# Inner transfers requested by ScalarE in slots 4 to 7, and expert weights loaded in pieces of 1 MB

**Profiler page.** The page is one execution under the profiler, slowest core; times in us unless marked ns, Lnnn a source line. Parts: engine busy times, 40 slices in busy tenths (PEclk is TensorE's granted clock), DMA queues, the critical chain, the costliest instruction groups (busy, mean ns, idle before and its releaser), DMA issues.

```text
span 1035.4 us, 24088 instructions
## 1 busy us (share of the span) xinstructions
PE 986.2 (95%) x7063; PEld 812.7 (78%) x7064; DVE 591.9 (57%) x1178; ACT 403.4 (39%) x732; POOL 250.3 (24%) x457
## 2 busy tenths in 40 slices
PE   7999999999999999999999819999999999999997
PEld 5888888888888888888877618788887877877885
DVE  6887777676676767675557315445454552452631
ACT  6544443444444343443334213334343432432522
POOL 5671312121120212121422201222212222222211
PEclk9999999999999999999999959999999999999999
DMA  9452222222211122210105435546556454454231
GB/s 323 132 182 83 83 83 73 82 82 82 80 65 51 63 82 82 83 54 30 42 32 184 143 114 155 160 114 179 151 163 182 133 162 118 134 165 130 73 92 43
DMA packets 61767, 115.59 MB, mean 112 GB/s; under 512 B 10494, under 2 KB 28542, under 8 KB 61696
## 3 DMA queue, kind: packets, MB, share of 16 engines
q1 hardware_dynamic: 52160, 93.64, 29.5%
q0 software_dynamic: 9248, 20.70, 6.7%
q10 hardware_dynamic: 288, 0.27, 0.1%
HBM read 76.66 MB, written 20.60 MB: 94 GB/s over the span
## 4 chain that ended last, share of the span: by engine, by line
PE 79%; DMA 11%; issue 6%; POOL 1%; POOLq 1%; ACT 1%; DVE 1%; SPq 0%; ACTq 0%; DVEq 0%
PE Y_ps L521 34%; PE H_ps L521 32%; PE X L513 5%; DMA out<-x,slot_rec 4%; DMA slot_rec<-route_table 3%; PE S L513 3%; PE X L668 2%; PE S L652 2%; DMA xg<-x_rows,slot_rec 1%; PE L_ps L639 1%; DMA prob<-x_rows,slot_rec 1%; DMA stage<-in_moe_w_out 1%; PE L_ps L521 1%; POOLq L1579 1%; DMA stage<-in_experts 0%
## 5 line engine op out<-in xcount | busy, mean ns | idle before, releaser
L521 PE MATMUL Y_ps<-wx,dh 128*128 128x512 f32 (+1 forms) x1184 | 379.1, 401 | 30.7 <-issue 30.0
L521 PEld LDWEIGHTS Y_ps<-wx,dh 128*128 128x128 f32 x1184 | 216.1, 190 | 74.2 <-issue 31.6
L521 PE MATMUL H_ps<-wx,xh 128*128 (+1 forms) x960 | 259.4, 392 | 0.4 <-issue 0.2
L521 PE MATMUL Y_ps<-wx,dl 128*128 128x512 f32 (+1 forms) x592 | 232.7, 393 | 0.0
L521 PEld LDWEIGHTS H_ps<-wx,xh 128*128 128x128 f32 x960 | 178.1, 188 | 37.3 <-issue 1.3
L521 PE MATMUL H_ps<-wx,xl 128*128 (+1 forms) x480 | 148.0, 390 | 0.0
L521 PEld LDWEIGHTS Y_ps<-wx,dl 128*128 128x128 f32 x592 | 112.0, 189 | 24.8
L1073 DVE TENSOR_TENSOR wx<-stage,wx (+1 forms) x58 | 70.3, 1224 | 106.4 <-ACT wx L1039 105.4
L1073 DVE TENSOR_TENSOR dl<-spread,dh 128x512 fp32r<-128x512 f32 x70 | 45.2, 686 | 116.2 <-ACT dh L827 116.2
L521 PEld LDWEIGHTS H_ps<-wx,xl 128*128 128x128 f32 x480 | 90.1, 188 | 18.9
L1501 POOL TENSOR_TENSOR var<-sumsq 128x1 f32<-128x1 f32 x36 | 7.2, 201 | 298.9 <-ACT stage L918 298.9
(11 more groups left out here) (220 smaller groups left out, 1274.0 us busy)
## 6 DMA issues: line engine op xcount, KB each, us to landing
stage<-in_experts SPq DMA_DIRECT2D x64, 512.0 KB, 3.6
spread<-turned SPq DMA_DIRECT2D x140, 128.0 KB
stage<-in_q SPq DMA_DIRECT2D x36, 256.0 KB, 3.9
stage<-in_v SPq DMA_DIRECT2D x36, 256.0 KB, 3.6
x_rows<-x SPq DMA_DIRECT2D x36, 256.0 KB, 2.4
stage<-in_k SPq DMA_DIRECT2D x35, 256.0 KB, 4.9
stage<-in_moe_w_out SPq DMA_DIRECT2D x4, 512.0 KB, 7.1
stage<-in_moe_w_in SPq DMA_DIRECT2D x3, 512.0 KB, 6.3
```

Of the source, the lines that this page charges most:

```text
L521: i = pe.matmul(acc[:, c0:c0 + HALF], x[:, kk, :], w(part, kk * cols + c0), start=first and x is hi and part == 0, stop=last and x is lo)
```

**Starting point.**

| what | value |
|---|---|
| median of three executions | 1034.59 us (1028.14 to 1037.64) |
| the profiled execution, its own time | 1037.04 us |
| its span in the profile | 1035.4 us |
| TensorE busy | 986.2 us, 95% of the span |
| VectorE, ScalarE, GpSimd busy | 57%, 39%, 24% |
| PE busy and granted clock, 580 to 600 us | 11.19 of 20 us, 0.86 |
| PE busy and granted clock, 600 to 620 us | 2.76 of 20 us, 0.50 |
| PE busy and granted clock, 640 to 660 us | 20.00 of 20 us, 1.00 |
| weight loads `stage<-in_experts` | 64 of 512 KB, 3.6 us median from issue to landing |
| inner transfers `spread<-turned` | 140 of 128 KB |

**Reference program.**

```python
# x: attention in chunks of 64 over (8, 8, 576, 64), laid out as 4608 rows of 512
h = x @ w_in                                  # 4608 x 1024
solu = h * softmax(h)
x = (layernorm(solu) * g_ln) @ w_out          # 4608 x 512
e_idx = argmax(x @ w_gate, axis=1)            # one of 8 experts for each row
gate_w = softmax(x @ w_gate)[e_idx]
eom = sigmoid(x @ w_output_gate)
for e in range(8):
    mask = e_idx == e
    h = relu(x[mask] @ w1[e])                 # w1: 512 x 1024
    out[mask] = gate_w[mask] * eom[mask, e] * (h @ w2[e])   # w2: 1024 x 512
```

**Change tried.** Three things change. In slots 4 to 7 (`s < QUEUED`) the four inner transfers are requested by ScalarE, behind its copy of the next slot's rows; SyncE requests them from slot 8 on, as before. SyncE's weight loads carry two neighbouring pieces each, 1 MB in all, into two neighbouring places of the ring, so a load waits until both old pieces are split. ScalarE's wait for a piece is counted in pairs.

```diff
+QUEUED = 8
+        def by_act(s):
+            return isinstance(s, int) and s < QUEUED
-        first_raw = [sem(f"first_raw{i}") for i in range(RING - 2)]
+        first_raw = [sem(f"first_raw{i}") for i in range(RING // 2 - 1)]
-        def split_pieces(eng, lo, hi, ready, each, part):
+        def split_pieces(eng, lo, hi, ready, part):
-                    eng.wait_ge(ready, (p + 1) * each)
+                    eng.wait_ge(*ready(p))
 # SyncE
-            def load_raw(p, done):
-                e = sp.value_load(i_act[0:1, bass.ds(p // PIECES, 1)], min_val=0, max_val=NE - 1)
-                row = (e * PIECES + p % PIECES) * P
-                to = stage[:, bass.ds(p % RING, 1), :, :].rearrange("p o l n -> p (o l n)")
-                sp.dma_start(to, experts[bass.ds(row, P), :]).then_inc(done, 16)
+            def load_raw(i, done):
+                e = sp.value_load(i_act[0:1, bass.ds(i // (PIECES // 2), 1)], min_val=0, max_val=NE - 1)
+                row = (e * PIECES + i % (PIECES // 2) * 2) * P
+                to = stage[:, bass.ds(i % (RING // 2) * 2, 2), :, :].rearrange("p o l n -> p o (l n)")
+                sp.dma_start(to, experts[bass.ds(row, 2 * P), :].rearrange("(o p) n -> p o n", o=2)).then_inc(done, 16)
-                if has(0) and not final(has) and not on_array(s):
+                if has(0) and not final(has) and not on_array(s) and not by_act(s):
                     spread_hidden(s)
-                        with sp.Fori(lo, hi) as p:
-                            wait_alone(sp, split, p + 1, passed)
-                            wait_alone(sp, raw_in, (p + RING) * 16, passed)
-                            load_raw(p + RING, raw_in)
-            sp.sem_inc(raw_in, PIECES * 16)
+                        with sp.Fori(lo // 2, hi // 2) as i:
+                            wait_alone(sp, split, i * 2 + 2, passed)
+                            wait_alone(sp, raw_in, (i + RING // 2) * 16, passed)
+                            load_raw(i + RING // 2, raw_in)
+            sp.sem_inc(raw_in, PIECES // 2 * 16)
-            for i in range(RING - 2):
-                load_raw(RING + i, first_raw[i])
-            for i in range(RING - 2):
+            for i in range(RING // 2 - 1):
+                load_raw(RING // 2 + i, first_raw[i])
+            for i in range(RING // 2 - 1):
                 sp.wait_ge(first_raw[i], 16)
                 sp.sem_inc(raw_in, 16)
             sp.wait_ge(slots_set, 1)
-            for i in range(RING - 2, RING):
-                sp.wait_ge(raw_in, (RING + i) * 16)
-                load_raw(RING + i, raw_in)
+            sp.wait_ge(raw_in, (RING - 1) * 16)
+            load_raw(RING - 1, raw_in)
 # ScalarE
+            def spread_hidden(s):
+                wait_alone(act, turned_d, moved(s), passed)
+                wait_alone(act, g1_lo, s, passed)
+                for g in range(4):
+                    act.dma_start(spread[:, g * (FF // 4):(g + 1) * (FF // 4)], turned[g * 32:(g + 1) * 32, :]).then_inc(spread_in, 16)
                 if has(1):
                     rows(s + 1)
+                if has(0) and not final(has) and not on_array(s) and by_act(s):
+                    spread_hidden(s)
-                    split_pieces(act, *mid, raw_in, 16, high)
+                    split_pieces(act, *mid, lambda p: (raw_in, (p // 2 + 1) * 16), high)
-                    split_pieces(act, *end, raw_in, 16, high)
+                    split_pieces(act, *end, lambda p: (raw_in, (p // 2 + 1) * 16), high)
 # VectorE
-                    split_pieces(dve, *mid, split_hi, 1, low)
+                    split_pieces(dve, *mid, lambda p: (split_hi, p + 1), low)
```

More of the change, by code:

```diff
@@ L1453, in slot @@
                 if has(0) or has(1):
-                    split_pieces(dve, *end, split_hi, 1, low)
+                    split_pieces(dve, *end, lambda p: (split_hi, p + 1), low)
             slot_steps(dve, slot, TABLED)
```

**Outcome.** Faster: a run takes 2.8% less time than it did.

The kernel with the change took 1005.7 us (median of four, 1003.36 to 1009.36), the one before 1036.12 us (median of four, 1028.14 to 1039.43). The ratio is 0.972, with a 95% interval of 0.966 to 0.979: 30 us faster. The profiled execution took 1003.36 us, its span is 1001.7 us, 33.7 us shorter than before.

What follows compares the result with a forecast made beforehand. TensorE was taken to bound the second stage at about 11.4 us a slot. Removing 28.4 us of hole and slow restart, against 1 to 3 us of new waits, gave about 26.5 us gain: 1008 us, range 1001 to 1018 us.

Steps and rivals of the forecast that it cites:

- The hole and the slow restart go nearly whole: TensorE, second stage, slot 4: ScalarE's requests remove the 26.06 us wait and 2.35 us of slow matmuls, 28.4 us together.
- The pairs bring fewer waits for landings, SyncE is ahead sooner: SyncE's weight loads: same bytes, fewer waits, so weights should be there in time without the hole; no separate gain given.
- ScalarE's four requests cost 2.4 us a slot, where it has idle time: ScalarE, slots 4 to 7: requesting the inner transfers takes about 2.4 us a slot out of its idle time.
- Without the hole GpSimd cannot catch up, and 1 to 3 us of new waits appear: GpSimd's scatter, record load and gather, 12.3 us in places, exceed TensorE's slot; 1 to 3 us of new waits.
- Transfers of 1 MB stretch GpSimd's chain by 1 us a slot and end at 1040 us: Strongest counter-case: large transfers ahead of GpSimd's small ones cost 1 us in some 33 slots, eating the 28 us; 1040 us.

**Why the prediction was right.**

The time, 1005.7 us, lies 2.3 us under the 1008 us that were predicted, inside the range of 1001 to 1018 us. The gain was 30.4 us where 26.5 us was predicted; the kernel before measured 1036.1 us here, 1.5 us more than the median that the prediction started from. The main cause was named rightly: a hole of 26.06 us in TensorE's work, because SyncE requests in the order of its program, and the inner transfers of slot 4, ready at 581.5 us, stood behind weight loads until 610.35 us. With ScalarE requesting them they went out at 581.44 us, and the hole and its slow restart went, 28.4 us together.

What shows the cause is how the hole's size follows the request. With the larger loads alone, SyncE requesting every inner transfer, the request went out at 591.38 us, and the hole was 7.89 us. With ScalarE's requests alone, the loads single as before, the first hole was gone, so the weights had not been late. And in that kernel a hole of 7.13 us came in slot 8, the first that SyncE requests again, whose transfers went out 10.4 us after the tile was ready.

- "The hole and the slow restart go nearly whole": right. The sum of 28.4 us is the greater part of the 33.7 us by which the two profiled spans differ. The transfers took longer to land than the 5 us of the prediction, about 7 us (requested at 581.44 us, `dh` from 588.84 us on), still in time for TensorE.
- "The pairs bring fewer waits for landings, SyncE is ahead sooner": right, but priced at nothing of its own, and that was the largest gap. The kernel with pairs alone took 1009.6 us, with ScalarE's requests alone 1019.3 us, with both 1005.7 us, so the pairs are worth 13.6 us beside the other half. The halves overlap: most of the hole goes with either. The pairs are what empties SyncE's backlog before slot 8. One pair takes one wait where two singles take two: in the backlog two single loads took 9.7 us and a pair 6.3 us.
- "ScalarE's four requests cost 2.4 us a slot, where it has idle time": the measured cost was a little more, 2.6 to 3.1 us, and the conclusion failed. The requests and the register loads behind them set ScalarE's first weight piece back by 4.7 us, and between that piece and the output copy it had only 2.1 us to spare. Output copy, second piece and inner copies then stand in a row. Slots 4 to 8 took 50.3 us; with ScalarE requesting for slot 4 alone they took 45.5 us, so this cost 4.9 us, and that kernel ran in 999.35 us. The step took idle time somewhere in the slot for idle time at the place of the cost.
- "Without the hole GpSimd cannot catch up, and 1 to 3 us of new waits appear": wrong in sign. From 640 to 940 us TensorE's idle time fell from 6.4 to 0.07 us, and a restart of 7.35 us against 5.47 us went too, 8.2 us in all. GpSimd's scatters landed in 2.8 us at the median instead of 4.2 us, but its record loads in 4.1 us instead of 2.8 us, so the sum hardly changed; the longest pass from a scatter to the next gather fell from 11.6 to 9.5 us. That chain was not a fixed 12.3 us. In the three other profiles of kernels with paired waits TensorE is idle for at most 0.11 us in this stretch, with transfers of 1 MB as well as with two of 512 KB behind one wait. That a collision of the scatter with the single loads is the cause is argued, not shown: one profile with single loads has quick scatters (3.0 us) and few late waits.
- "Transfers of 1 MB stretch GpSimd's chain by 1 us a slot and end at 1040 us", the way to the other side: it did not come. The record loads did land 1.3 us later, but the scatters landed 1.4 us sooner, and TensorE waited for 0.07 us in 300 us.

The profiles add up: 28.4 for the hole, less 4.9 in slots 4 to 8, plus 8.2 in the late waits is 31.7 of 33.7 us. So two misses, of +8.2 - (-2) = 10 us and -4.9 us, partly cancelled out. That the predicted sum came out nearer than its terms was luck.

The Trainium skill, page "DMA: Bandwidth & Descriptors", section "Issuing engines are not separate DMA queues", says that transfers of all engines run on the same 16 DMA engines, and that starting them on several engines "will only save the time on the sequencer it takes to initiate the DMA". A request here costs about 0.6 us at the median, on SyncE (0.597) as on ScalarE (0.626), so by that sentence four of them would save some 2.4 us (an estimate). The measurement decides against the "only": a second engine saves also the waits that stand ahead of a request in the first engine's order, 29 us for the request of slot 4 (ready at 581.48 us, requested at 610.35 us).

**What to carry to other kernels.**

An engine that requests transfers is a queue in the order of its program, and each wait in it delays everything behind it. Ask of each request not only what it waits for but how much of other work stands ahead of it at the moment it becomes ready, above all at the start of a stage, where a backlog of loads is largest. Moving the urgent request to another engine costs time there (here 4.9 us over four slots), so move only the one that stands behind the backlog, and reduce the waits of the backlog itself: here one wait for two pieces did more (1009.6 us) than a second engine (1019.3 us), and the best kernel had both, with one slot moved (999.35 us).

**What the runs showed of the hardware.**

- A load of 512 KB landed in 3.6 us at the median and one of 1 MB in 5.0 us: 1.4 us for the second half, so about 2.2 us of the 3.6 us don't depend on the size (an estimate from these two medians, with other traffic under way). The Trainium skill, page "DMA: Bandwidth & Descriptors", section "Anatomy of one DMA — SWDGE (gpsimd) path", gives a fixed cost of about 2.0 us for GpSimd's path; these loads of SyncE come near it.
- The larger load in one request or in two behind one wait made no difference (1005.7 and 1006.5 us), though two requests of 512 KB cost SyncE twice 0.35 us and one of 1 MB 0.39 us.
- TensorE comes back slowly from a wait of 7 to 8 us as from one of 26 us: 24 matmuls took 7.56 us behind 7.89 us of waiting and 7.83 us behind 26.06 us, against 5.47 us. In the long hole the granted clock was 0.50 from 600 to 620 us, the lower of its two levels. A hole here costs its length and some 2 us.
- The time of one execution varies: 9 us over seven executions of the kernel before and over four of the one with ScalarE's requests alone and single loads, but 1.3 to 1.9 us in each of the three kernels with paired waits that ran beside it. The changed kernel itself varied by 6 us, so this is no rule.
